# The low part of a head's last 64 keys moves into the empty half of the high part's tile

**Profile.** One profiled execution on the slowest core, in us unless ns is written; L12 is line 12 of the kernel. 1 busy time (PEld: TensorE's weight loads), 2 busy tenths in 40 slices (PEclk: granted clock), 3 DMA queues, 4 the chain that ended last, 5 costly groups with the idle time before them and its releaser, 6 DMA issues.

```text
span 930.4 us, 16766 instructions
## 1 busy us (share of the span) xinstructions
PE 901.0 (97%) x5992; PEld 889.2 (96%) x5992; DVE 600.1 (64%) x1266; ACT 478.1 (51%) x1084; POOL 364.6 (39%) x463
## 2 busy tenths in 40 slices
PE   5699999999999999999999999999999999999998
PEld 4599899999999999999999999999999999999998
DVE  6688678766665667563335777775676775776750
ACT  4678777776655666543223554442443442444420
POOL 6699776665453544521012233322233231224200
PEclk9999999999999999999999999999999999999999
DMA  8353332232222211100032333221232121121101
GB/s 267 124 179 108 95 95 71 72 96 60 67 66 60 70 60 60 40 2 29 1 125 60 108 122 102 69 79 61 79 95 63 46 69 60 54 69 46 46 1 68
DMA packets 29249, 70.85 MB, mean 76 GB/s; under 512 B 3360, under 2 KB 14672, under 8 KB 29072
## 3 DMA queue, kind: packets, MB, share of 16 engines
q1 hardware_dynamic: 29164, 69.78, 23.8%
q10 hardware_dynamic: 4, 0.00, 0.0%
HBM read 59.88 MB, written 9.88 MB: 75 GB/s over the span
## 4 chain that ended last, share of the span: by engine, by line
PE 93%; DVE 3%; issue 1%; ACT 1%; POOL 1%; DMA 1%; DVEq 0%; POOLq 0%; ACTq 0%
PE bank L1664 27%; PE bank L1503 25%; PE bank L1671 16%; PE bank L1523 8%; PE bank L1456 6%; PE bank L1470 5%; PE bank L1484 5%; DMA f_qk<-x_raw 1%; DVE w_lo_even L1161 0%; ACT soft L789 0%; PE bank L1556 0%; PE bank L1577 0%; DVE soft L1115 0%; POOL soft L666 0%; DVE w_lo L1095 0%
## 5 line engine op out<-in xcount | busy, mean ns | idle before, releaser
L1503 PE MATMUL bank<-xs_hi,w_hi 128*128 128x256 f32 (+1 forms) x576 | 174.7, 303 | 1.0 <-ACT h_raw L773 0.7
L1503 PE MATMUL bank<-xs_hi,w_lo 128*128 128x256 f32 (+1 forms) x576 | 170.7, 296 | 0.0
L1503 PE MATMUL bank<-xs_lo,w_hi 128*128 128x256 f32 (+1 forms) x576 | 170.6, 296 | 0.0
L643 POOL TENSOR_SCALAR soft<-soft,rden 128x384 f32<-128x384 f32 (+4 forms) x144 | 90.4, 646 | 117.0 <-DVE rden L1101 103.9
L1503 PEld LDWEIGHTS bank<-xs_hi,w_hi 128*128 128x128 f32 x576 | 109.2, 190 | 2.1 <-issue 1.3
L1503 PEld LDWEIGHTS bank<-xs_lo,w_hi 128*128 128x128 f32 x576 | 109.4, 190 | 0.8
L1503 PEld LDWEIGHTS bank<-xs_hi,w_lo 128*128 128x128 f32 x576 | 109.3, 190 | 0.0
L1115 DVE CUSTOM_DVE_ANT_0 soft<-bank,causal 128x384 f32<-128x384 f32 (+4 forms) x144 | 79.4, 560 | 37.8 <-PE bank L1456 36.7
L1124 DVE TENSOR_TENSOR pt_lo<-bank,pt_hi 128x384 fp32r<-128x384 f32 (+4 forms) x144 | 71.2, 503 | 49.5 <-ACT pt_hi L741 48.0
L729 ACT ACTIVATE soft<-soft,neg_max 128x384 f32<-128x384 f32 (+4 forms) x144 | 88.9, 618 | 22.9 <-DVE neg_max L1115 21.8
L1671 PE MATMUL bank<-g_hi,wd_lo 128*128 128x384 f32 x288 | 96.2, 334 | 0.0
(11 more groups left out here) (147 smaller groups left out, 2263.5 us busy)
## 6 DMA issues: line engine op xcount, KB each, us to landing
qk_raw<-in_qk SPq DMA_DIRECT2D x32, 576.0 KB, 3.9
raw_even<-in_w SPq DMA_DIRECT2D x18, 512.0 KB, 3.7
raw_odd<-in_w SPq DMA_DIRECT2D x17, 512.0 KB, 3.5
w_raw<-in_w SPq DMA_DIRECT2D x16, 384.0 KB, 5.3
v_raw<-in_v SPq DMA_DIRECT2D x32, 160.0 KB, 2.2
y_raw<-y_dram SPq DMA_DIRECT2D x3, 1536.0 KB, 8.7
outT<-o_stage SPq DMA_DIRECT2D x24, 192.0 KB, 1.9
raw_even<-in_w SPq DMA_DIRECT2D x6, 256.0 KB, 3.6
```

The costliest lines, as they stand in the source:

```text
L643: nc.gpsimd.tensor_scalar(part, part, rden[n % 2][:, i:i + 1], 1.0, ALU.mult, ALU.mult).then_inc(prob_done, 1)
L1503: ins = nc.tensor.matmul(up_ps[g][:, 0:width1(c)], up1_w(w, f, g, kc), x[:, kc, 0:width1(c)], start=(kc == 0 and at == 0), stop=(kc == KC ...
```

**Old kernel.**

| | before |
|---|---|
| time, median of 3 runs | 932.98 us (932.75 to 933.5) |
| profiled execution, its own time | 932.2 us |
| its span | 930.4 us |
| PE busy | 901.0 us (97%), 5992 matmuls |
| DVE busy | 600.1 us (64%) |
| ACT busy | 478.1 us (51%) |
| POOL (GpSimd) busy | 364.6 us (39%) |
| chain that ended last | PE 93%, DVE 3%, line 1484 not among its lines shown |
| mean granted clock of TensorE | 0.996 of full speed |

**Task.**

```python
scores = scale * np.matmul(q, k.transpose(0, 1, 3, 2))      # (4, 8, 576, 576)
scores = np.where(causal, -1000000000.0, scores + np.minimum(bias, 0.0))
attn = np.exp(scores - np.max(scores, axis=-1, keepdims=True))
attn = attn / (np.sum(attn, axis=-1, keepdims=True) + 1e-09)
x = np.matmul(attn, v)                                       # heads joined: (2304, 512)
h = np.maximum(np.maximum(x @ w1, x @ w2), x @ w3)
y = h @ w_out
out = ((y @ w_a) * (y @ w_b)) @ w_out2
```

**Change tried.** The last key tile of a head uses only 64 partitions. Its low part is now written to partitions 64 to 127 of the same columns of `pt_hi`, by a DVE instruction of its own over 64 partitions and 64 columns; the subtraction for `pt_lo` of the last query tile then covers four key blocks (256 columns in place of 320), and `pt_lo` has no fifth block. In the host's layout of v the 64 rows that were zero repeat the last 64 keys, so that one product with `v_st` sums both parts. `output` issues one matmul in place of two for this key tile, and waits on one more semaphore.

```diff
-            pt_lo = sb("pt_lo", [P, PT_COLS], F32R)
+            pt_lo = sb("pt_lo", [P, LO_COLS], F32R)
...
+        def lo_blocks(i):
+            return min(i + 1, QT - 1)
+
+        def half(of, part):
+
+            return of[DH * part:DH * part + DH, PT_COLS - LAST:PT_COLS]
+
+        def half_tr(m):
+            k = len(tiles(m)) - 1
+            at = TOP[QT - 1] + (QT - 1) * LAST
+            return tr_bank(m, k)[0:DH, at:at + LAST]
...
             def pt_lo_sub(m, k):
                 dve.wait_ge(pt_hi_done, TB[m] + k + 1)
                 i = tiles(m)[k]
-                nc.vector.tensor_tensor(pt_view(pt_lo, i), tr_view(m, k), pt_view(pt_hi, i).bitcast(F32), ALU.subtract
-                                        ).then_inc(pt_lo_done, 1)
+                blocks = lo_blocks(i)
+                if i == QT - 1:
+                    nc.vector.tensor_tensor(half(pt_hi, 1), half_tr(m), half(pt_hi, 0).bitcast(F32), ALU.subtract
+                                            ).then_inc(pt_half_done, 1)
+                nc.vector.tensor_tensor(pt_view(pt_lo, i, blocks), tr_view(m, k, blocks),
+                                        pt_view(pt_hi, i, blocks).bitcast(F32), ALU.subtract).then_inc(pt_lo_done, 1)
...
             def output(m):
                 pe.wait_ge(v_split, m + 1)
                 pe.wait_ge(pt_lo_done, TB[m + 1])
+                pe.wait_ge(pt_half_done, m + 1)
                 need(pe, x_done, m)
...
-                    todo = [(j, pt) for j in range(QT) if P * j < hi for pt in (pt_hi, pt_lo)]
+                    todo = [(j, pt) for j in range(QT) if P * j < hi for pt in (pt_hi, pt_lo)[0:2 if j < QT - 1 else 1]]
...
     v_tiles[:, :SEQ] = v.reshape(N_HEADS, SEQ, DH)
+    v_tiles[:, SEQ:] = v_tiles[:, SEQ - LAST:SEQ]
```

More of the change, by code:

```diff
@@ L34 @@
 PT_COLS = PT_STEP * (QT - 1) + SEQ
+LO_COLS = PT_STEP * (QT - 2) + SEQ
 ZERO = P * (QT - 1)
+LAST = SEQ - P * (QT - 1)
 FRONT = HEADS
@@ L337, in program @@
         tr_done = sem("tr_done")
-        pt_hi_done, pt_lo_done = sem("pt_hi_done"), sem("pt_lo_done")
+        pt_hi_done, pt_lo_done, pt_half_done = sem("pt_hi_done"), sem("pt_lo_done"), sem("pt_half_done")
         pv_done = sem("pv_done")
@@ L423, in t_sb, with pt_view, tr_view @@
             return t_first if c == 0 else t_later
[L425 to L429, removed]
-            i = tiles(m)[k]
-            return tr_bank(m, k)[:, TOP[i]:TOP[i] + (i + 1) * ROWS[i]].rearrange("p (j n) -> p j n", j=i + 1)
+        def pt_view(pt, i, blocks):
+            at = min(P * i, pt.shape[1] - PT_STEP * blocks)
+            skip = P * i - at
+            return pt[:, at:at + PT_STEP * blocks].rearrange("p (j n) -> p j n", j=blocks)[:, :, skip:skip + ROWS[i]]
+        def tr_view(m, k, blocks):
+            i = tiles(m)[k]
+            return tr_bank(m, k)[:, TOP[i]:TOP[i] + blocks * ROWS[i]].rearrange("p (j n) -> p j n", j=blocks)
+        def lo_blocks(i):
[6 more added lines that the diff above has]
+            return tr_bank(m, k)[0:DH, at:at + LAST]
         def early_w2(n):
@@ L740, in pt_hi_copy @@
                     need(act, pv_done, m)
-                nc.scalar.activation(pt_view(pt_hi, tiles(m)[k]), tr_view(m, k), ACT.Copy).then_inc(pt_hi_done, 1)
+                blocks = tiles(m)[k] + 1
+                nc.scalar.activation(pt_view(pt_hi, tiles(m)[k], blocks), tr_view(m, k, blocks), ACT.Copy
+                                     ).then_inc(pt_hi_done, 1)
             def other_half(x):
```

**Outcome.** Change in run time: +0.2%.

The changed kernel takes 935.19 us (median of 16 runs, 934.7 to 935.88), the kernel before 933.53 us in the same session (932.55 to 934.17). The ratio is 1.002 with a 95% interval of 1.0013 to 1.0027: slower by about 1.7 us, where 2.2 us less was forecast.

What follows compares the result with a forecast made beforehand. The prediction took PE to bound the kernel where the change acts. From 932.98 us it took 2.6 us for the removed matmuls and added 0.4 us for stalls, giving 930.8 us, range 929.6 to 933.2 us.

Steps and rivals of the forecast that it cites:

- PE sets the pace, and 32 removed matmuls save 2.6 us: Output on PE: PE has almost no gaps; one 64-column matmul fewer per head, 0.08 us each on the mean, saves 2.6 us.
- The last low part is ready about 0.15 us later: DVE before each output: 0.22 us for the extra subtraction, 0.07 us less for the shortened one, about 0.15 us later.
- A margin of 0.59 us holds the extra work, and 0.4 us are lost to stalls: Between DVE's last subtraction and the output: 0.59 us in one slot suffices; 0.4 us for stalls in the first stretch.
- Nothing else changes: Rest of the kernel: PE's other work and its order stay as before, with no term in the sum.
- the delay by VectorE as the way to the other side: Every slot: DVE's extra instruction stalls PE 0.2 us per head, 6.4 us in all, giving 936.8 us; slower by over 0.2%: 0.12.

**Why the prediction was wrong.**

The main cause: VectorE's extra subtraction stands on the path to the output in the slots where that path had almost no slack, and PE's waits there give back the whole gain of the removed matmuls (2.9 us lost against 2.3 us won, by the medians); on top, the narrower tile moved the second layer's tiles by 192 bytes, which slowed its matmuls (1.65 us). With the old addresses kept, the change took 933.05 us against 932.50 us (ratio 1.0005, 0.9996 to 1.0014); with the extra subtraction also put behind the large one, the later queries taken first, and the wait for it behind the products that do not need it (the late wait, below), 930.29 us (0.9975). With the addresses moved and nothing else, the kernel before took 934.15 us (1.0019).

- *PE sets the pace, and 32 removed matmuls save 2.6 us.* Right. With the product removed and VectorE's extra subtraction left out too, the time fell from 932.50 to 930.16 us (ratio 0.9969, 0.9957 to 0.9980), and the first to the last output took 382.0 us in place of 384.9 us. Where nothing waits, one output holds PE for 1.59 us in place of 1.70 us.
- *The last low part is ready about 0.15 us later.* In the tight slots it is twice that. The extra subtraction takes 0.22 us as estimated. But before, the last two subtractions ran in 1.09 us, from 154.41 to 155.50, less than the 0.69 and 0.49 us that they take apart, so the second started while the first still ran; after, the three take 1.39 us, from 155.77 to 157.16, each starting when the one before has ended. That is 0.30 us more. With the small one behind both, the two large ones overlapped again (1.02 us together). Why nothing overlaps the small one was not tested. The Trainium skill, page "VectorE: DVE Perf Modes", section "The TRN2 errata — SBUF-src ops pay a fixed extra latency per instruction", says that VectorE instructions which read SBUF are slower by a fixed cost per instruction and not by a constant factor. The trace agrees that a part of the time is fixed, with 0.22 us for 64 columns beside 0.42 us for 256; it cannot tell whether reading SBUF causes it.
- *A margin of 0.59 us holds the extra work, and 0.4 us are lost to stalls.* This step failed. The margin was read from one slot near 301 us, taken for the whole second stretch, and only guessed to be thinner before 150 us. That slot is of the loosest kind. Near 155 us the output began only 0.19 us after VectorE was done, and where VectorE releases it, it begins 0.10 us after: 0.09 us of slack against 0.30 us of extra work. PE then waits, and the next weights are loaded later too, so the scores and the output took 2.34 us where they took 2.17 us before and take 2.08 us with the late wait. VectorE released 18 of the 32 outputs after the change. With the late wait, a slot is 0.29 us shorter (10.41 us in place of 10.70) in seven places and 0.09 us shorter (13.71 us in place of 13.80) in eight, which makes 2.75 us. By the medians the loss is 933.05 - 930.29 = 2.8 us, not 0.4 us.
- *Nothing else changes.* Wrong, and no term of the sum stood for it. The second layer took 415.9 us in place of 414.2 us, its matmuls 336 ns in place of 334 ns on the mean. Moving the tiles alone brings this about (415.4 us), and keeping them in place removes it (413.9 us). By the medians the move costs 934.15 - 932.50 = 1.65 us. Why 192 bytes matter stays open. Two groups that read only tiles which did not move slowed less (from 84.2 us of busy time for 252 matmuls to 84.3 and 84.5 us, against 84.6 and 84.7 us where the weights moved), the first layer's products did not slow although their tiles moved as far, and no run varied the distance. The Trainium skill, page "SBUF — State Buffer", section "Who interferes with whom", gives PE read ports of its own and lets only the ports that VectorE and GpSimd share cause contention. By that, no other engine slows PE's reads; no run here shows whether another engine has a part in this loss.

The sum with measured terms, by the medians: the removed product 930.16 - 932.50 = -2.3 us, the waits 933.05 - 930.16 = +2.9 us, the addresses +1.65 us, together +2.2 us beside a measured 935.19 - 933.53 = +1.7 us, which is inside the intervals of the runs.

The forecast named the delay by VectorE as the way to the other side, at 0.2 us for every head and 936.8 us. That mechanism was the right one; it reached 18 of the 32 outputs. The rest of the loss came from the addresses, which the forecast did not name.

**What to carry to other kernels.**

Before work is put on an engine that is busy for only 63% of a stretch (180.15 of 287 us here), read the slack at each kind of place where the bounding engine waits for it, in the tightest slot: it was 0.09 us in one kind, 0.16 us in another and 0.49 us in a third. If a new operand part is ready later than the rest, make it last and wait for it just before the instruction that reads it; that order turned 933.05 us into 930.29 us here. And keep the addresses of all other tiles when a tile shrinks, or a gain in one stage is mixed with a change in another.

**What the runs showed of the hardware.**

- The start addresses of tiles can change the pace of matmuls that have no other change. With tiles 192 bytes per partition lower, the second layer's 2376 matmuls went from 334 to about 336 ns on the mean, about 0.4% of that layer's time (414.2 to 415.9 us), at a granted clock of 1.00 in both. From start to start 99% of them took 173 or 174 ns before and 66% after, the others 169 to 185 ns. The first layer's products kept their 147 ns for 320 columns with their tiles moved as far.
- A matmul that VectorE released began 0.10 us after the end of the VectorE instruction, in all 18 outputs where this was so.
- A second loss followed: in 16 of these the first matmul's 256 columns held PE for 0.19 us in place of 0.12 us. Near 155 us, the load of the next weights began 0.08 us after that matmul, where before it began with it.
- Two subtractions of 512 and 320 columns on VectorE ran in 1.09 us, where they take 0.69 and 0.49 us apart. With one of 64 columns in between, three of 512, 64 and 256 columns ran without any overlap, in 1.39 us.
